# Token-major attention, 14 of its 24 groups placed in the steps of the MLP's first part

**Profiler page.** The page is one execution under the profiler, slowest core; times in us unless marked ns, Lnnn a source line. Parts: engine busy times, 40 slices in busy tenths (PEclk is TensorE's granted clock), DMA queues, the critical chain, the costliest instruction groups (busy, mean ns, idle before and its releaser), DMA issues.

```text
span 599.4 us, 8504 instructions
## 1 busy us (share of the span) xinstructions
PE 560.4 (93%) x3048; PEld 466.7 (78%) x3048; DVE 228.5 (38%) x442; ACT 235.5 (39%) x467; POOL 255.9 (43%) x227
## 2 busy tenths in 40 slices
PE   2799899969999998999999999999899999999995
PEld 2698789747888886888888888888678888788884
DVE  4456776752213213324333323221555433431111
ACT  3478777744424332534353432532333221400000
POOL 7464652615457444475584654834141220000000
PEclk9999999979999998999999999999999999999999
DMA  8779993342233232222322334223031100000000
GB/s 155 155 140 175 137 206 74 69 140 71 70 105 105 74 109 84 71 86 71 105 71 71 107 123 158 71 70 104 2 106 52 71 19 17 36 19 19 28 26 35
DMA packets 85168, 51.04 MB, mean 85 GB/s; under 512 B 50576, under 2 KB 75152, under 8 KB 84752
## 3 DMA queue, kind: packets, MB, share of 16 engines
q1 hardware_dynamic: 84176, 47.46, 31.3%
q0 software_dynamic: 960, 3.15, 1.4%
HBM read 46.27 MB, written 3.15 MB: 82 GB/s over the span
## 4 chain that ended last, share of the span: by engine, by line
PE 83%; DVE 6%; ACT 5%; issue 2%; POOL 1%; DMA 1%; ACTq 0%; SPq 0%; DVEq 0%
PE bank L666 73%; PE bank L672 3%; ACT prob L504 2%; PE bank L684 2%; PE bank L713 2%; PE bank L726 2%; ACT kwin L496 1%; PE bank L701 1%; ACT q_bd L485 1%; DVE row_neg L910 1%; DVE x L1029 1%; DVE q_bd L914 1%; DMA q_nat<-in_q 1%; PE bank L687 1%; DVE row_max L905 1%
## 5 line engine op out<-in xcount | busy, mean ns | idle before, releaser
L666 PE MATMUL bank<-xT,w1s 128*128 128x512 f32 x576 | 143.6, 400 | 4.1 <-POOL w2s L403 2.6
L666 PE MATMUL bank<-w2s,hs 128*128 128x512 f32 x576 | 139.2, 391 | 0.0
L666 PEld LDWEIGHTS bank<-xT,w1s 128*128 128x128 f32 x576 | 110.2, 193 | 28.4 <-POOL w2s L403 3.4
L666 PEld LDWEIGHTS bank<-w2s,hs 128*128 128x128 f32 x576 | 107.5, 188 | 22.6 <-DVE hs L1043 0.5
L666 PE MATMUL bank<-zs,tokT 128*128 128x512 f32 x432 | 103.7, 393 | 1.5 <-DVE zs L1087 1.5
L401 POOL TENSOR_TENSOR w1s<-w_raw,w1s 128x512 fp32r<-128x512 f32 x48 | 61.9, 1290 | 97.2 <-ACT w2s L542 97.2
L666 PEld LDWEIGHTS bank<-zs,tokT 128*128 128x128 f32 x432 | 80.0, 188 | 18.1 <-issue 1.9
L600 ACT ACTIVATE hs<-bank 128x512 fp32r<-128x512 f32 x48 | 28.7, 598 | 155.8 <-PE bank L666 155.8
L1043 DVE SCALAR_TENSOR_TENSOR hs<-bank,hs 128x512 fp32r<-128x512 f32 x48 | 33.1, 690 | 137.6 <-ACT hs L600 137.6
L403 POOL TENSOR_TENSOR w2s<-w_raw,w2s 128x512 fp32r<-128x512 f32 x48 | 62.0, 1291 | 0.0
L464 POOL DMA_DIRECT2D out<-x x12 | 6.8, 564 | 106.5 <-DVE x L1065 106.1
(11 more groups left out here) (90 smaller groups left out, 663.7 us busy)
## 6 DMA issues: line engine op xcount, KB each, us to landing
w_raw<-in_moe_w_ch SPq DMA_DIRECT2D x96, 256.0 KB, 2.8
k_nat<-in_k SPq DMA_DIRECT2D x8, 384.0 KB, 4.6
q_nat<-in_q SPq DMA_DIRECT2D x16, 192.0 KB, 5.0
vblk<-in_v SPq DMA_DIRECT2D x4, 768.0 KB, 6.4
out<-x POOLq DMA_DIRECT2D x12, 256.0 KB, 2.3
vwin<-in_v SPq DMA_DIRECT2D x16, 176.0 KB
tok_raw<-in_moe_w_tok_r SPq DMA_DIRECT2D x6, 384.0 KB, 3.6
tok_raw<-in_moe_w_tok_i SPq DMA_DIRECT2D x6, 384.0 KB, 4.6
```

The costliest lines, as they stand in the source:

```text
L666: mm = pe.matmul(dst, lhs(a), rhs(b), start=first and i == 0, stop=last and i == 2)
```

**Timings so far.**

| What | Value |
|---|---|
| median of 3 runs (lowest, highest) | 600.31 us (597.38, 600.7) |
| the profiled execution, its time | 601.22 us |
| its span | 599.4 us |
| PE busy | 560.4 us, 93% |
| PE weight loads | 466.7 us, 78% |
| DVE, ACT, POOL busy | 228.5, 235.5, 255.9 us |
| chain that ended last: PE | 83% |
| DVE, ACT in that chain | 6%, 5% |

**Task.**

```python
# q, k, v: 2 batches, 8 heads, 768 tokens, 64 dims
block, window = 32, 16
k_sum = k.reshape(B, H, nb, block, D).max(axis=3)
v_sum = v.reshape(B, H, nb, block, D).mean(axis=3)
scores_l = scale * q @ k.T        # kept where |i - j| < 16, else -1e9
scores_s = scale * q @ k_sum.T + log(block)
a = softmax(concat([scores_l, scores_s]))
attn = a @ concat([v, v_sum])     # to x: 2 x 768 x 512

xn = (x - mean) / sqrt(var + 1e-6) * g_ln
x = x + relu(xn @ w_ch1) @ w_ch2  # 512 -> 2048 -> 512
theta = x @ w_theta
y = w_tok_r @ (x * cos(theta)) + w_tok_i @ (x * sin(theta))
u = x + y
out = u + relu(u @ w_ch)
```

**Modification.** Groups are ordered by token thirds: four pairs of one batch for tokens 0 to 255, then the same pairs for 256 to 511, and so on, so two token tiles are complete after each four groups. Ten groups (`AHEAD`) run before the MLP; the other fourteen, and the norm of chunk 1, run one per step of chunk 0. The mask is added on VectorE, out of the bank into `masked`, and no longer by two matmuls. Queries are loaded by token and transposed two tiles at a time (two transposes a group, four before), then copied as two diagonal halves. Keys are loaded by token as well, six loads per half batch. The key windows are formed per group. Values are loaded per group. The block sums are spread between the low parts of keys. The hidden product uses one bank in chunk 0.

```diff
+    AHEAD = 10
+    EARLY_PAIRS = 6
+    KSLOTS = 6
...
+    def scores_bank(n):
+        return banks[0] if n < AHEAD and n % 2 else banks[5]
...
+    def pair_of(n):
+        return n // (GROUPS * BPAIRS) * BPAIRS + n % BPAIRS
+    def third_of(n):
+        return n % (GROUPS * BPAIRS) // BPAIRS
...
 sync:
+            load_k(0, 0)
+            load_blocks(0)
+            sp.wait_ge(zeroed, 1)
+            load_v(0)
+            load_v(1)
+            load_k(0, 1)
+            load_v(2)
+            load_q(1)
+            load_w(0, 0)
+            place_means(0)
+            place_means(1)
+            load_blocks(1)
+            load_w(1, 1)
...
+            place_means(2)
+            load_v(3)
+            place_means(3)
+            load_k(1, 0)
+            load_v(4)
+            place_means(4)
+            load_q(2)
+            load_blocks(2)
...
+            load_v(8)
+            place_means(8)
+            load_q(3)
+            load_blocks(3)
...
+            def load_v(n):
+                if n >= 3:
+                    sp.wait_ge(pv_done, n - 2)
...
 gpsimd:
+            for step in range(halves):
+                sum_blocks(0, step)
+            mean_blocks(0)
+            k_low(0)
+            for n in range(1, AHEAD):
+                part = (n - 1) % 3
+                if n - 1 < 9:
+                    blocks = 1 + (n - 1) // 3
+                    if part == 0:
+                        sum_blocks(blocks, 0)
+                    elif part == 1:
+                        sum_blocks(blocks, 1)
+                        sum_blocks(blocks, 2)
+                    else:
+                        sum_blocks(blocks, 3)
+                        sum_blocks(blocks, 4)
+                        mean_blocks(blocks)
+                k_low(n)
+            ln_power(0)
+            ln_power(1)
+            w_low(0, 0)
+            w_low(1, 1)
+            k_low(AHEAD)
+            ln_power(2)
+            ln_power(3)
...
 tensor:
-                for a in range(2):
-                    pe.matmul(ps_scores[r % 2][:, :], identr[:, :],
-                              mask[:, a, g:g + GROUP].rearrange("p j n -> p (j n)"), start=a == 0, stop=False)
...
+            for m in range(AHEAD + 2):
+                if m < BPAIRS:
+                    turn_k(m, 0)
+                    turn_k(m, 1)
+                elif m in (7, 8):
+                    turn_k(m - 3, 0)
+                    turn_k(m - 3, 1)
+                if m <= AHEAD:
+                    turn_q(m)
...
+                if m >= 4:
+                    values(m - 4)
+                if m >= 2:
+                    scores(m - 2)
+                if m >= 3:
+                    turn_p(m - 3)
...
+            for s in range(FT):
+                hidden(s, 0)
+                if AHEAD + s < N_GROUPS:
+                    scores(AHEAD + s)
+                if AHEAD - 1 + s < N_GROUPS:
+                    turn_p(AHEAD - 1 + s)
+                if s in LATE_KEYS:
+                    turn_k(*LATE_KEYS[s])
...
+                if s >= 1:
+                    project(s - 1)
...
+                    values(AHEAD - 1 + s)
+                if AHEAD + 1 + s < N_GROUPS:
+                    turn_q(AHEAD + 1 + s)
...
 vector:
+                dve.tensor_tensor(masked[:, n % 2], scores_bank(n)[:, :].rearrange("p (j n) -> p j n", j=GROUP),
+                                  mask[:, g:g + GROUP], ALU.add).then_inc(added, 1)
+                dve.wait_ge(added, n + 1)
+                dve.tensor_reduce(row_max[:, n % 2], masked[:, n % 2], AX.X, ALU.max).then_inc(maxed, 1)
```

More of the change, by code:

```diff
@@ L107, in longformer_block @@
     XT = TMP + 8192
-    assert o <= XT + 32768, o - XT
-    mask = at("mask", [P, 2, QT, P], F32R, XT + 75776)
+    assert o <= XT, o - XT
     xT = at("xT", [P, 2, 2, KD, TOK], F32R, XT)
@@ L185, in longformer_block, with v_loads, v_landed @@
     out_v = out.rearrange("b s d -> (b s) d")
+    def pair_of(n):
+        return n // (GROUPS * BPAIRS) * BPAIRS + n % BPAIRS
+    def third_of(n):
+        return n % (GROUPS * BPAIRS) // BPAIRS
+    def v_loads(n):
+        return 4 if third_of(n) == 1 else 5
+    def v_landed(n):
+        return 16 * sum(v_loads(m) for m in range(n % 3, n + 1, 3))
+    LN_TURN = {5: 4, 6: 5, 9: 6, 10: 7}
+    LN_START = {3: 4, 4: 5, 7: 6, 8: 7}
+    LATE_KEYS = {0: (6, 0), 1: (6, 1), 2: (7, 0), 3: (7, 1)}
+    THETA_SPLIT = 13
     def over_bodies(eng, body, looped=CHUNKS - 1):
-        for c in range(CHUNKS):
+        for c in range(1, CHUNKS):
             body(BODY * c, c)
@@ L206, in ln_slot, with block_columns, block_keys, window_columns @@
         return n if counted(n) and n < CT else 0
[L208 to L217, removed]
+    def block_columns(n, part):
+        return kwin[:, n % 2, part, :, 0:WIN0]
+    def block_keys(n):
+        return kT[pair_of(n) % KSLOTS][:, KMAX0:KMAX0 + WIN0].unsqueeze(1).broadcast_to([P, GROUP, WIN0])
+    def window_columns(n, part):
+        return kwin[:, n % 2, part, :, WIN0:P]
+    def window_keys(n):
+        first = kT[pair_of(n) % KSLOTS][:, KCOL0 - (WINDOW - 1) + TILE * GROUP * third_of(n):KCOLS]
+        return bass.AP(first.tensor, first.offset, [list(first.ap[0]), [TILE, GROUP], [1, WCOLS]])
+    def q_diagonal(n, part, hh):
+        return q_bd[TILE * hh:TILE * (hh + 1), n % 3, part, :, TILE * hh:TILE * (hh + 1)]
+    def q_bank_half(n, hh):
+        return queries_bank(n)[TILE * hh:TILE * (hh + 1), 0:2 * P].rearrange("p (j i) -> p j i", j=GROUP)
     def z_tile(part, t):
         return zs[:, part].rearrange("p (a s) n -> p s a n", a=2)[:, t]
[L223 to L231, removed]
     block = nc.Block()
@@ L256, in load_v @@
[L256 to L268, removed]
@@ L270, in place_means, with load_k, load_q @@
-            def place_means(i, slot):
+            def load_k(b, half):
+                if b == 1:
+                    sp.wait_ge(k_turned, 4 * half + 4)
+                heads = slice(BPAIRS * half, BPAIRS * (half + 1))
+                for t in range(ST):
+                    sp.dma_start(k_nat[:, t, heads, :], k_rows[b, :, t, heads, :]).then_inc(k_in[half], 16)
+            def load_q(c):
+                if c >= 2:
+                    sp.wait_ge(q_turned, BPAIRS * (c - 1))
+                for t in range(2):
+                    sp.dma_start(q_nat[:, c % 2, t], q_rows[c // GROUPS, :, c % GROUPS, t]).then_inc(q_in[c % 2], 16)
@@ new lines, in _ @@
+            load_v(8)
+            place_means(8)
+            load_q(3)
+            load_blocks(3)
+            load_v(9)
+            place_means(9)
+            load_w(2, 0)
+            load_v(10)
+            place_means(10)
+            load_w(3, 1)
+            load_v(11)
+            place_means(11)
+            for s in range(FT):
+                if s == 1 or s == 5:
+                    load_q(4 + s // 5)
+                if 12 + s < N_GROUPS:
+                    load_v(12 + s)
+                    place_means(12 + s)
+                load_w(s + 4, s % 2)
+                if s == 4:
+                    sp.wait_ge(vmean_done, PAIRS // 2)
+                    sp.dma_start(th_raw[:, :, :], theta_v).then_inc(theta_in, 16)
@@ L314, in _ @@
+            with sp.Fori(FT // 2 + 2, 5 * FT // 4) as it:
                 for r in range(2):
@@ L364, in _ @@
-            pool.wait_ge(consts, n)
+                n_const += 2
+            pool.wait_ge(consts, n_const)
             pool.memset(minus_half[:, :], -0.5).then_inc(consts, 1)
             pool.memset(half_pi[:, :], 0.5 * math.pi).then_inc(consts, 1)
[L367 to L378, removed]
-                                       ALU.add).then_inc(vsum_step, 1)
-                    steps += 1
-                    pool.wait_ge(vsum_step, steps)
-                    half //= 2
-                if n >= 2:
-                    for s in range(2):
-                        pool.wait_ge(v_in[s], 160 * (n - 1))
-                pool.tensor_scalar(vmean[:, slot], vblk[:, 0], 1.0 / BLOCK, None, ALU.mult).then_inc(vmean_done, 1)
-                return steps
@@ L390, in k_low, with sum_blocks @@
-            def k_low(i, slot):
-                for part, (cols, src) in enumerate(k_columns(slot)):
-                    pool.wait_ge(k_hi, 3 * i + part + 1)
-                    last = pool.tensor_tensor(kwin[:, slot, 1][:, :, cols], src,
-                                              kwin[:, slot, 0][:, :, cols].bitcast(F32), ALU.subtract)
-                last.then_inc(k_lo, 1)
+            pool.wait_ge(consts, n_const + 2)
+            halves = BLOCK.bit_length() - 1
+            def sum_blocks(n, step):
+                half = BLOCK // 2 ** (step + 1)
+                if step == 0:
+                    pool.wait_ge(vblk_in, 16 * (n + 1))
+                else:
+                    pool.wait_ge(vsum_step, halves * n + step)
+                pool.tensor_tensor(vblk[:, 0:half], vblk[:, 0:half], vblk[:, half:2 * half],
+                                   ALU.add).then_inc(vsum_step, 1)
```

(280 more changed lines are left out.)

408 lines of the change are left out of this document (161 added, 247 removed).

**Outcome.** Change in run time: +8.8%.

The changed kernel takes 654.06 us (651.9 to 655.84), the kernel before 600.5 us beside it: ratio 1.0883, 95% interval 1.0844 to 1.0921. It is 8.8% slower.

What follows compares the result with a forecast made beforehand. The prediction took TensorE to bound the attention nearly and the MLP steps fully. It summed an MLP start at about 106 us, 39 us for late groups and keys, and 460 us of MLP to 605 us, range 584 to 621.

Steps and rivals of the forecast that it cites:

- TensorE work goes down by two mask matmuls and two query transposes a group: In each attention group: mask matmuls (0.66 us) and two of four query transposes (about 0.23 us) go, some 21 us of TensorE.
- A late group adds 2.65 us to a step: In the MLP steps: fourteen moved groups at 2.65 us of TensorE each, plus late keys, add 39 us.
- The MLP without late groups: In the kernel before: the MLP effectively starts at 140 us and leaves 460 us behind it.
- A new chain through the value blocks: In the ten early groups: block sums precede low keys, blocks 2 and 3 load after values(1) and values(5); waits about 15, 17, 17 us.
- the forecast's list of starts: Scores of the ten early groups start at 22, 37, 41, 45, 60, 64, 67, 84, 88 and 91 us.
- Other groups follow each other by 3 to 4 us: Early groups without a block wait: unstated pace in the score starts, such as 37, 41, 45 us.
- The strongest way to the other side: Early phase: blocks land sooner, three waits cost 5 us less each, MLP starts at 90, kernel 589 us; faster had chance 0.36.
- the 106 forecast: New start of the MLP: after the last early scores at 91 us, weight splits, low keys and norm add 15 us.
- break-even: The MLP start at which the changed kernel would equal the kernel before: 101 us.

**Why the prediction was wrong: right in direction, short by 49 us.**

The kernel is 8.8% slower because its ten early groups no longer pipeline. The first MLP product starts at 143.2 us, for 131.35 before, with only ten of 24 groups done, and the fourteen others still have to be paid for inside the MLP, where they and their late keys cost 41 us. Two things make the early phase long, and an experiment acts on each: loads of value blocks 2 and 3 that wait for the product with the values of earlier groups (moved forward alone: 654.06 to 636.45 us), and a loop over three engines of 8.3 us a group (with that product and the normalising behind it one iteration later on top: 618.07 us). Together they are 36 of the 54 us lost. The second edit was not tried without the first.

Point by point:

- TensorE work goes down by two mask matmuls and two query transposes a group, some 21 us. Right in count, 96 matmuls fewer; but its busy time fell only from 560.4 to 558.2 us, largely because the pieces of the early phase take about twice as long: all ten early score products take 2.8 us, for 1.45 in most groups of the kernel before.
- A late group adds 2.65 us to a step, steps stay TensorE-bound, and with the late keys that makes 39 us. Nearly right. A step of the kernel after has pieces of 4.05 (hidden and scores), 0.47, 2.77 (project), 0.67 and 0.37 us, together 8.3, so 2.79 of it is the group. In two of the steps with a layer norm TensorE waits a further 3.2 us each for copies of ScalarE and VectorE. From the first MLP product to the end it is 40.9 us more than before.
- The MLP without late groups takes 460 us from an effective start at 140 us. This term was 8 us too small. The forecast counted 36 MLP matmuls as done by 148.7 us; 60 were, so its own way of counting gives a start at 134.4 us, and from the first product, at 131.35 us, to the end of the span it is 468 us. With 40.9 us more the kernel after needs 508.9 us behind its first MLP product, forecast were 499.
- A new chain through the value blocks, about 15, 17 and 17 us from one group's scores to the next or next but one. Right in kind, and it was the best part of the forecast: measured were 12.9 from the scores of group 0 to those of group 1, 22.6 from group 2 to group 4 (said to be 17, and 19 in the forecast's list of starts) and 23.3 us from group 6 to group 7. Block 3 is loaded only once the values product of group 5 is done, and the loop puts that product 7.1 us behind the scores of group 6.
- Other groups follow each other by 3 to 4 us. This is the step that failed. It stood only in the list of starts, 37, 41, 45 and 60, 64, 67 and 84, 88, 91, and was close to the pace of the kernel before, 3.1 to 4.1 us between most of its groups; no reason was given why it should hold. The six ordinary intervals took 55.4 us for 22 forecast: 33.4 of the 37 us by which the start of the MLP missed (143.2 for 106). The rest is 3.6 us in the three block waits, 2.9 us in the tail, less 2.7 us at the start.

The miss of 49 us is thus 37 us in the start of the MLP, 10 us behind it, and 2 us between the span and the time.

The pace could have been seen in the diff. Before, values of group m - 6 stood in the same iteration as scores of group m - 4, and the copy it needs had been made an iteration earlier, ahead of the exponent of the next group. After, values(m - 4) needs a copy that ScalarE makes in this iteration, behind exponent(m - 3); this exponent needs scores(m - 3) of the last iteration; and scores(m - 2) is behind values(m - 4). With one iteration more between them, six of the nine groups follow their neighbour by 3.7 to 6.6 us where it was 8.3 us and more. Part of this gain is TensorE's clock, which rose with it: three of the ten score products took 1.5 to 1.6 us for 2.8.

The strongest way to the other side, block waits 5 us shorter each and 589 us, did not come about; with the waits for blocks 2 and 3 taken away the kernel still took 636.45 us. Nor was the start of the MLP all that was wrong: with both orders mended it came at 105.45 us, half a microsecond from the 106 forecast, and the kernel took 618.07 us and not 605, as 510.55 us passed behind it. So break-even was not at a start of 101 us. By these spans it is at about 89 us (an estimate: 599.4 less 510.55).

What was not the main cause: the mask on VectorE (left out altogether, 648.5 us, a group 7.38 for 8.26 us), and TensorE's clock by itself. The granted clock reads 0.50 in 25 to 75 us, the 1.2 GHz level, where TensorE was busy half of the time; with extra transposes, results unused, in its idle stretches it read 0.88 from 33 to 60 us, the scores took 1.56 us for 2.8, the group still 6.53 us, and the kernel 645.94 us. So the slow level comes with the waiting and lengthens the loop in turn, by about 1.7 us a group. The Trainium skill, "TensorE: Matmul & The Clock Gate", "Part 1: The HAM clock gate", has the same two levels and says the slow one is the idle state. This case agrees in the durations: the twelve score matmuls take 2.82 us in the half-idle phase and 1.45 us inside the full steps of the MLP.

Left open: how to win back the last 16 us above the kernel before. With both orders mended the MLP starts 25.9 us earlier than before, and 42.5 us more pass behind that start. The trace shows where the early phase is still long: the wait for block 1 (TensorE idle 8.0 us), the layer norm that stands ahead of a mask add in VectorE's program (5.5 us, 3.96 of them for two operations that take 0.75 us each where only the loads were moved), and the norm's wait behind a weight split (2.3 us in the chain that ended last). TensorE also waits 5.3 us for block 3, but beside the chain that ended last. None of these was tried by itself.

**What to carry to other kernels.**

When a software pipeline is made shallower, or its order changed, follow one item round: from the product, through each engine's queue in program order, back to what stands ahead of the next product. If the path closes within one iteration, its sum and not the busiest engine is the pace (here 8.26 us, of which TensorE is busy 5.25), and the pace of the kernel before says nothing. Loads that sit in one queue behind waits for late results need the same look: put the load whose consumer comes first ahead of them (here 17.6 us for two lines moved).

**What the runs showed of the hardware.**

The granted clock of a record does not always say how fast TensorE ran. With the mask left out the row of 25 to 100 us (stretch, its length, busy us of TensorE, its weight loads, VectorE, ScalarE and GpSimd, then the granted clock, the DMA share and GB/s) reads 1.00:

```profile
25.00:100.00 75.00, 34.09 (x216) 30.89 (x216) 21.71 (x59) 20.41 (x61) 22.66 (x27) 1.00 0.37 90
```

Yet its twelve score matmuls take 2.82 us, as they do in the changed kernel where the record says 0.50, and not 1.45 to 1.56. The durations decide, and they are of the 1.2 GHz level. It is not this run alone: in the kernel with both orders mended 17 to 40 us reads 1.00, and the three score products in it take 2.80, 2.79 and 2.80 us. The Trainium skill, "TensorE: Matmul & The Clock Gate", "Seeing it yourself", warns that such clock events have been unreliable on trn2, which this run agrees with.
